# First expert's second product as seven half-size products in four of six token halves

**Profiler page.** How to read it: one execution, slowest core, us unless ns; L and a number is a source line. 1 busy time by engine, 2 the same in 40 slices (tenths; PEclk the granted TensorE clock), 3 DMA queues, 4 the chain that set the end, 5 groups by cost and what they waited for, 6 DMA issues and landing times.

```text
span 797.5 us, 15555 instructions
## 1 busy us (share of the span) xinstructions
PE 790.6 (99%) x6158; PEld 648.5 (81%) x6158; DVE 541.6 (68%) x902; ACT 454.0 (57%) x737; POOL 62.7 (8%) x156
## 2 busy tenths in 40 slices
PE   8999999999999999999999999999999999999998
PEld 5888888888888888888888888888888888888886
DVE  7989988987532646247452336666799698779775
ACT  4768787778453356255464447666645455445453
POOL 1233333222100000000000000000000000000000
PEclk9999999999999999999999999999999999999999
DMA  8846875766848965177674576545923740472002
GB/s 296 308 157 192 260 212 187 229 151 180 267 95 291 329 234 195 43 260 243 225 249 158 211 251 236 182 172 169 387 117 102 270 146 28 146 245 111 26 1 80
DMA packets 79896, 152.34 MB, mean 191 GB/s; under 512 B 6224, under 2 KB 30928, under 8 KB 79824
## 3 DMA queue, kind: packets, MB, share of 16 engines
q1 hardware_dynamic: 79824, 151.35, 56.6%
HBM read 94.70 MB, written 56.62 MB: 190 GB/s over the span
## 4 chain that ended last, share of the span: by engine, by line
PE 98%; DMA 1%; DVE 0%; ACT 0%; SPq 0%; issue 0%
PE hid_a L741 24%; PE hid_b L741 24%; PE scores_ps L741 22%; PE attn_ps L741 14%; PE probs_ps L741 8%; PE attn_ps L734 3%; PE scores_ps L706 2%; PE probs_ps L718 1%; DMA raw<-w_in 1%; DVE w_in_lo L1157 0%; ACT w_in_hi L872 0%; SPq L466 0%; ACT part L872 0%; DVE shifted L1178 0%; DVE unit_max L1175 0%
## 5 line engine op out<-in xcount | busy, mean ns | idle before, releaser
L872 ACT ACTIVATE ring_hi<-g_blk 128x512 fp32r<-128x512 f32 x168 | 105.9, 632 | 107.2 <-PE hid_b L741 40.3
L1157 DVE TENSOR_TENSOR ring_lo<-g_blk,ring_hi 128x512 fp32r<-128x512 f32 x168 | 115.6, 688 | 37.3 <-ACT ring_hi L872 34.1
L1021 ACT ACTIVATE g_out<-g_out 128x512 f32<-128x512 f32 x72 | 45.4, 630 | 71.4 <-DVE g_out L1283 41.1
L741 PE MATMUL scores_ps<-x_op_P_hi,w_hi 128*128 128x512 f32 x144 | 56.1, 390 | 0.0
L741 PE MATMUL scores_ps<-x_op_P_lo,w_hi 128*128 128x512 f32 x144 | 56.0, 389 | 0.0
L741 PE MATMUL scores_ps<-x_op_P_hi,w_lo 128*128 128x512 f32 x144 | 56.0, 389 | 0.0
L741 PE MATMUL hid_b<-ring_hi,w_hi 128*128 128x512 f32 x128 | 49.9, 390 | 0.0
L741 PE MATMUL hid_b<-ring_hi,w_lo 128*128 128x512 f32 x128 | 49.8, 389 | 0.0
L741 PE MATMUL hid_b<-ring_lo,w_hi 128*128 128x512 f32 x128 | 49.8, 389 | 0.0
L1157 DVE TENSOR_TENSOR w_lo<-w_raw,w_hi 128x1792 fp32r<-128x1792 f32 (+2 forms) x24 | 33.6, 1401 | 10.0 <-ACT w_hi L872 9.7
L1157 DVE TENSOR_TENSOR x_op_P_lo<-op_raw,x_op_P_hi 128x1024 fp32r<-128x1024 f32 x21 | 25.7, 1224 | 20.8 <-ACT x_op_P_hi L872 20.6
(11 more groups left out here) (178 smaller groups left out, 2037.8 us busy)
## 6 DMA issues: line engine op xcount, KB each, us to landing
g_scratch<-g_out SPq DMA_DIRECT2D x96, 256.0 KB, 2.7
g_blk<-g_scratch SPq DMA_DIRECT2D x48, 512.0 KB, 7.6
attn_buf<-qk_in SPq DMA_DIRECT2D x32, 440.0 KB, 5.9
attn_buf<-v_in SPq DMA_DIRECT2D x32, 384.0 KB, 3.9
ln_scratch<-lnT SPq DMA_DIRECT2D x24, 512.0 KB, 6.1
w_raw<-w_in SPq DMA_DIRECT2D x16, 512.0 KB, 4.1
ln_even<-ln_scratch SPq DMA_DIRECT2D x12, 512.0 KB, 6.9
ln_odd<-ln_scratch SPq DMA_DIRECT2D x12, 512.0 KB, 6.9
```

Of the source, the lines that this page charges most:

```text
L741: mm = pe.matmul(psum, weights[i], data[j], start=first and n == 0, stop=last and n == 2, skip_group_check=goes_on)
L872: return act.activation(dst, src, ACT.Copy)
L1021: act.activation(x, x, ACT.Prelu, alpha=0.01).then_inc(s_g[q], 1)
L1157: return ve.tensor_tensor(dst, x, hi.bitcast(f32), ALU.subtract)
```

**Timings so far.**

| what | value |
|---|---|
| median of 3 runs | 799.87 us (799.45 to 801.79) |
| span of the profiled execution | 797.5 us |
| TensorE matmul busy | 790.6 us, 99% of the span, 6158 instructions |
| VectorE busy | 541.6 us, 68% |
| ScalarE busy | 454.0 us, 57% |
| GpSimd busy | 62.7 us, 8% |
| TensorE in the chain that ended last | 98% |
| DMA | 152.34 MB, mean 191 GB/s |

**Computes.**

```python
x = attention(q, k, v, mem_k, mem_v)            # 3072 x 512
h = x @ w_in                                    # 512 -> 1024
e = np.exp(h - h_max); sm = e / (e.sum(-1) + 1e-9); solu = h * sm
ln = (solu - mu) / np.sqrt(var + 1e-6) * g_ln   # rows of 1024
x2 = ln @ w_out                                 # 1024 -> 512: the product that the change touches
h2 = x2 @ w2_in; g = np.maximum(0.01 * h2, h2)  # 512 -> 2048
out = g @ w2_out                                # 2048 -> 512
```

**Modification.** Halves 0 and 5 keep the plain product. Halves 1, 2 and halves 3, 4 form two spans; the product of each is computed as seven products of half the rows and half the output blocks, each over two 512-token-wide accumulators. A span's seven products are 14 units of 12 matmuls; a unit takes two row blocks (1024 elements a row) at once, in a ring of three. VectorE forms the sums T3, T2, T4 and T1 of the normalised rows in place (`xt3` and so on). The weights' sums (`xw_*`) are made from a second load of `w_out` in the tail of the first stage. Partial results are kept and added into four output blocks (`keep*`, `c11`, `c22`, `c12`, `c21`) and stored one by one. The second expert's weight groups 2 and 3 are loaded and converted later, partly in that expert's own loop, and its operand P3 too. Excerpt of the diff:

```diff
+X2_SPANS = ((1, 2), (3, 4))
+PLAIN = (0, HALVES - 1)
+
+
+def pair(p, s):
+    return [(p, s, d) for d in range(2)]
+
+
+X2_UNITS = [unit for p, s in (
+    ("P1", 0), ("P2", 0), ("P6", 0), ("P5", 0), ("P7", 0), ("P1", 1), ("P4", 0), ("P3", 0),
+    ("P2", 1), ("P6", 1), ("P5", 1), ("P7", 1)) for unit in pair(p, s)]
+X2_UNITS += [("H", 0, 0), *pair("P4", 1), *pair("P3", 1), *(("H", 0, d) for d in range(1, KM))]
+X2_COUNT = {unit: u + 1 for u, unit in enumerate(X2_UNITS)}
+X2_ALL = len(X2_UNITS)
+X2_SOURCE = dict(P1=(0, 0), P6=(0, 0), P5=(0, 0), P2=(0, KM), P4=(0, KM), P7=(1, 0), P3=(1, KM))
+WIDE_RING = 3
+XW_ORDER = ((1, 0), (0, 0), (1, 1), (0, 1))
...
+W2_BUFFER = (4, 5, 6, 0, 2, 1, 0, 2, 2, 3, 2, 3, 2, 3, 2, 3)
 
 
 def w2_loads(j):
+    if j < 3:
+        return (2, 2, 3)[j]
     return W2_BUFFER[:j + 1].count(W2_BUFFER[j])
+
+
+def w2_signal(j):
+    return min(W2_BUFFER[j], 4)
...
-        ("x2", 0, 2), ("ln_hi", 0, 5), ("solu", 22), ("stats_a", 22), ("ln_lo", 0, 5),
-        ("hidden", 23, 0), ("square", 22), ("ln_hi", 0, 6),
+        ("x2", 0, 2), ("ln_hi", 0, 5), ("solu", 22), ("stats_a", 22), ("ln_lo", 0, 5), ("xw_scale", 0),
+        ("hidden", 23, 0), ("square", 22), ("ln_hi", 0, 6), ("xw_sum", 0),
         ("x2", 0, 3), ("stats", 22), ("ln_lo", 0, 6), ("norm", 22),
-        ("hidden", 23, 1), ("tr", 22), ("ln_hi", 0, 7),
-        ("x2", 0, 4), ("ln_lo", 0, 7),
-        ("hidden", 23, 2), ("ln_hi", 1, 0), ("ln_lo", 1, 0),
-        ("hidden", 23, 3),
-        ("x2", 0, 5), ("neg_max", 23), ("expo1", 23),
-        ("x2", 0, 6), ("ln_hi", 1, 1), ("solu", 23), ("stats_a", 23), ("ln_lo", 1, 1), ("square", 23),
-        ("x2", 0, 7), ("ln_hi", 1, 2), ("stats", 23), ("ln_lo", 1, 2), ("norm", 23),
-        ("x2", 1, 0), ("ln_hi", 1, 3), ("tr", 23), ("ln_lo", 1, 3),
-        ("x2", 1, 1), ("ln_hi", 1, 4), ("ln_lo", 1, 4),
-        ("x2", 1, 2), ("ln_hi", 1, 5), ("ln_lo", 1, 5),
-        ("x2", 1, 3), ("ln_hi", 1, 6), ("ln_lo", 1, 6),
-        ("x2", 1, 4), ("ln_hi", 1, 7), ("ln_lo", 1, 7),
-        ("x2", 1, 5),
-        ("x2", 1, 6),
-        ("x2", 1, 7),
+        ("hidden", 23, 1), ("tr", 22), ("ln_hi", 0, 7), ("xw_scale", 1),
+        ("x2", 0, 4), ("ln_lo", 0, 7), ("xw_sum", 1),
+        ("hidden", 23, 2), ("xs_hi", 0), ("xs_lo", 0),
+        ("hidden", 23, 3), ("load_ln", 2),
+        ("x2", 0, 5), ("neg_max", 23), ("xw_hi", 0), ("xw_lo", 0), ("expo1", 23),
+        ("x2", 0, 6), ("xw_hi", 1), ("solu", 23), ("stats_a", 23), ("xw_lo", 1), ("square", 23), ("xs_hi", 1), ("xs_lo", 1),
+        ("x2", 0, 7), ("stats", 23), ("xw_hi", 2), ("xw_lo", 2), ("norm", 23), ("xw_hi", 3), ("xw_lo", 3), ("tr", 23),
...
+def split(u):
+    return ("xs_hi", u), ("xs_lo", u)
+
+
+X2_STEPS = (
+        (*split(2), ("stage_x2", 0), ("store_x2", 0), ("load_ln", 3), ("load_w2", 0), ("load_w2", 1), ("load_ln", 4)),
+        (*split(3), ("xt3", 0, 0), ("xt3", 0, 1)),
+        (("keep1", 0), ("xt2", 0, 0), *split(4), ("xt2", 0, 1)),
+        (("xt4", 0, 0), *split(5), ("xt4", 0, 1)),
+        (("xt1", 0, 0), ("xt1", 0, 1), *split(6), ("c11", 0), ("store_c", 11, 0)),
+        split(7),
+        (("keep2", 0), *split(8)),
+        split(9),
+        split(10),
+        split(11),
+        (("keep3", 0), *split(12), ("c22", 0), ("store_c", 22, 0)),
+        (*split(13), ("xt3", 1, 0)),
+        (("keep1", 1), *split(14), ("xt3", 1, 1)),
+        (*split(15), ("xt2", 1, 0)),
+        (("c21", 0), ("store_c", 21, 0), ("load_t", 0, 0), ("load_t", 0, 1), *split(16), ("load_ln", 5), ("xt2", 1, 1)),
+        (*split(17), ("xt4", 1, 0)),
+        (("c12", 0), ("store_c", 12, 0), *split(18), ("xt4", 1, 1)),
+        (*split(19), ("xt1", 1, 0)),
+        (("xt1", 1, 1), *split(20), ("c11", 1), ("store_c", 11, 1)),
+        (*split(21), ("t_sums", 0, 0), ("store_t", 0, 0)),
+        (("keep2", 1), *split(22), ("t_sums", 0, 1), ("store_t", 0, 1)),
+        (*split(23), ("load_op", 0, 0), ("load_op", 0, 1), ("load_op", 0, 2)),
+        split(24),
+        split(25),
+        (("keep3", 1), ("c22", 1), ("store_c", 22, 1), *split(26)),
+        (("operand", 0, 0), ("load_op", 0, 3), *split(27)),
+        (("operand", 0, 1), ("load_op", 0, 4), *split(28)),
+        (("c21", 1), ("store_c", 21, 1), ("operand", 0, 2), ("load_op", 0, 5), *split(29)),
+        (("w2_sum", 0), *split(30)),
+        (("load_w2", 2), ("c12", 1), ("store_c", 12, 1), *split(31), ("w2_hi", 0), ("w2_lo", 0), ("operand", 0, 3), ("load_op", 0, 6)),
+        (("operand", 0, 4), ("w2_sum", 1)),
+        (("w2_hi", 1), ("w2_lo", 1), ("operand", 0, 5), ("w2_sum", 2)),
+)
...
+                            sp.wait_ge(s_tr, NT)
+                            sp.wait_ge(s_xw_lo, len(XW_ORDER))
+                            sp.wait_ge(s_ln_lo, K1)
+                        else:
+                            sp.wait_ge(s_xs_lo, x2_done("P3", 0))
...
+                elif j == 2:
+                    sp.wait_ge(s_unit, x2_done("P3", 1))
+                elif j in (3, 5):
+                    sp.wait_ge(s_unit, X2_ALL)
+                    sp.wait_ge(s_x2_out[1], 16)
+                elif j == 4:
...
+            def x2_unit(u):
+                p, s, d = X2_UNITS[u]
+                if d == 0:
+                    if p == "P1" and s == 0:
+                        pe.wait_ge(s_solu, NT - 1)
+                    elif p == "P2" and s == 0:
+                        pe.wait_ge(s_solu, NT)
+                    elif p == "P1" or p == "P5" and s == 0:
+                        pe.wait_ge(s_x2_copy, KM)
+                    elif p == "P2":
+                        pe.wait_ge(s_c[11], 2 * s)
+                    elif p == "P5":
+                        pe.wait_ge(s_c[12], 2 * s)
+                    elif p == "P6":
+                        pe.wait_ge(s_k1, 2 * s + 2)
+                    elif p == "P7":
+                        pe.wait_ge(s_k2, 2 * s + 2)
+                    elif p == "P4":
+                        pe.wait_ge(s_k3, 2 * s + 2)
+                    elif p == "P3":
+                        pe.wait_ge(s_c[22], 2 * s + 2)
+                    elif p == "H":
+                        pe.wait_ge(s_c[21], 2)
+                        pe.wait_ge(s_c[11], 4)
+                if p in ("P6", "P5"):
+                    pe.wait_ge(s_xw_lo, XW_COUNT[d, 0 if p == "P6" else 1])
+                pe.wait_ge(s_xs_lo, u + 1)
+                x = wide[(u + 2) % WIDE_RING]
+                if p == "H":
+                    for m in range(KM):
+                        for k in range(2):
+                            mm = split_product(x2_ps[1][m], [w[:, 2 * d + k, m * P:(m + 1) * P] for w in w_out1],
+                                               [y[:, k, :] for y in x], d == 0 and k == 0, d == KM - 1 and k == 1)
+                else:
+                    weights, first, column = {
+                        "P1": (w_out1, 0, 0), "P2": (w_out1, KM, 0), "P4": (w_out1, KM, QUARTER), "P6": (xw[0], 0, 0),
+                        "P7": (xw[0], 0, QUARTER), "P3": (xw[1], 0, 0), "P5": (xw[1], 0, QUARTER)}[p]
+                    bank = x2_z if p == "P2" else x2_y if p in ("P5", "P3") else x2_x[s]
+                    fresh = p in ("P1", "P2", "P5")
+                    for f in range(2):
+                        place = slice(column + f * P, column + f * P + P)
+                        for k in range(2):
+                            mm = split_product(bank[f], [w[:, first + 2 * d + k, place] for w in weights],
+                                               [y[:, k, :] for y in x], fresh and d == 0 and k == 0, d == 1 and k == 1,
+                                               not fresh)
+                mm.then_inc(s_unit, 1)
...
+            def xw_scale(i):
+                act.wait_ge(s_xw_in[i], 32)
+                for kh in range(2):
+                    for r in range(2):
+                        k = KM * kh + 2 * i + r
+                        x = xw_raw[i][kh][:, r, :]
+                        op = act.activation(x, x, ACT.Copy, scale=g_col[:, k:k + 1])
+                op.then_inc(s_xw_scale, 1)
...
+            def xs_hi(u):
+                p, s, d = X2_UNITS[u]
+                if u == 0:
+                    act.wait_ge(s_values, UNITS)
+                elif u < WIDE_RING:
+                    act.wait_ge(s_x2, (6, 8)[u - 1])
+                else:
+                    act.wait_ge(s_unit, u - WIDE_RING + 1)
+                if p == "H":
+                    h, k = HALVES - 1, 2 * d
+                    act.wait_ge(s_ln_in[h % 2][d], 16 * (h // 2 + 1))
+                else:
+                    th, k = X2_SOURCE[p]
+                    h, k = X2_SPANS[s][th], k + 2 * d
+                    if p in ("P1", "P2", "P3"):
+                        act.wait_ge(s_ln_in[h % 2][k // 2], 16 * (h // 2 + 1))
+                    else:
+                        act.wait_ge(s_xt, xt_count(dict(P6="t2", P5="t1", P7="t3", P4="t4")[p], s, d))
```

(208 more changed lines are left out.)

125 lines of the change are left out of this document (62 added, 63 removed).

**Effect.** The kernel now needs 2.4% more time.

| | before | after |
|---|---|---|
| median | 800.26 us (799.45 to 801.79) | 820.1 us (818.48 to 820.94) |
| span of the profiled execution | 797.5 us | 819.0 us |
| matmuls recorded | 6158 | 6110 |
| from the last hidden matmul to the second expert's first product (x2 stage) | 117.2 us | 127.5 us |
| from there to the last first-layer product of the second expert that goes into `scores_ps` (its loop) | 224.5 us | 234.9 us |

The ratio is 1.024, interval 1.0223 to 1.0257: slower by about 20 us, where 4 us of gain was forecast. The 48 matmuls did go, yet both stages grew by 10 us. The lengths in the last two rows are differences of start times in the two traces.

The account below looks back on a forecast made before the run. TensorE was taken to bound the kernel (98% of the chain that ended last): 10.9 us of matmuls saved less 7.5 us of waits gave 3.4 us, put at 4 us, so 795.9 us, range 791.0 to 800.5.

Parts of the forecast that it names:

- the sum of waits: TensorE waits in both spans and the next stage, forecast at 7.5 us in all, against 10.9 us of matmuls removed.
- The matmuls saved: Output products on TensorE: 384 matmuls before, 336 after; 48 x 0.2267 = 10.9 us leave the bounding engine.
- The chain of sums in the first span: VectorE's preparation and sums T3, T2, T4, T1 delay TensorE: unit 4 by 3.3 us, unit 5 about 1, unit 6 about 2.2.
- 0.5 us in the second span: Allowance for TensorE waits in the second span, whose sums are spread one to a unit: 0.5 us.
- the way to a slower result: One late load (raw weights in the tail, or later second-expert weights) blocks in-order ScalarE and VectorE: 8 us more, 803 us.
- 0.5 us for late weight conversions: Allowance for TensorE waits on late weight conversions in the next stage, the second expert: 0.5 us.
- the chance of slower (0.12): Whole kernel: chance 0.12 of slower by over 0.3%, beside 0.70 for faster and 0.18 for within 0.3%.

**Why the prediction was wrong.**

The forecast was 795.9 us: 10.9 us of matmuls saved, less 7.5 us of TensorE waits, rounded up to a gain of 4 us. The step that failed is the sum of waits. It had nothing for transfers that are issued too late, and 0.5 us for the second expert, where the runs showed 21.3 us. The change made the kernel slower mainly because transfers at three places are issued too late in a list that is taken in order, each place holding ScalarE or VectorE while everything behind it in their lists, and so TensorE, waits. With the raw `w_out` loads alone moved ahead the kernel took 811.05 us; with only the loads of the second expert's weight groups 6 and 7 one iteration earlier, 810.33 us; with only the last half's load behind the store of a result block, 815.92 us; with all three 798.78 us, against 820.1 us for the change and 800.7 us for the kernel before. So 21.3 us of the change's time are these three places, and with them mended it gains 1.9 us (ratio 0.9976, interval 0.9964 to 0.9988).

1. **The matmuls saved: right.** The forecast took 48 x 0.2267 = 10.9 us off. 48 fewer are in the trace, and with the transfers at the three places moved the stage from the last hidden product to the second expert lasted 113.1 us: 117.2 before, - 10.9, + 6.8 us of waits.

2. **The chain of sums in the first span: right in kind and in total, with some luck.** The forecast gave VectorE's sums T3, T2, T4, T1 and the preparation before them 6.5 us of TensorE waits, plus 0.5 us in the second span. What stays once the transfers are mended is 6.8 us in the stage. It lies otherwise, though: unit 4 waited 1.7 us where 3.3 were forecast, unit 5 0.6 instead of 1.0, unit 6 1.7 instead of 2.2, and unit 2, which had no term, 1.0 us. Durations of 1.22 and 1.06 us, taken from operations of the same shape in the kernel before, came out as 1220 and 1060 ns.

3. **The tail of the first stage: the first missing term.** The sum left out the wait for the raw weights and named it only as the way to a slower result. ScalarE waited 10.3 us for them, since they were issued from 206.3 us on, landed after some 8 to 11 us, and ScalarE reached its step on them at 206.4. Moving these loads alone took 9.0 us off. The material was there: the issues of that stretch and their places in the list of steps can be set against when each step is due.

4. **The buffers of a result block: the second missing term.** ScalarE's copy of P6 in the second span waited 6.4 us for a 256 KB store which was issued behind 2 MB of operands and 2 MB of rows. With the rows behind the store the kernel took 4.2 us less.

5. **"0.5 us for late weight conversions": mis-sized by nearly 10 us.** The loop of the second expert grew from 224.5 to 234.9 us. It was not the conversions' work, as supposed, but two loads issued in the iteration that consumes them: VectorE waited 5.65 and 4.6 us, and TensorE 4.6 and 1.5 us behind it. With both loads one iteration earlier and the same conversions in place, the loop takes 225.9 us. The 1.4 us that remain are what this term should have held; which of the moved conversions or loads cause them stays open.

6. **Half speed behind a gap: not in the forecast at all.** Between 196 and 440 us of the changed kernel TensorE's late starts add up to 31.4 us, and 7.4 us of these are matmuls 0.43 us apart, the lower of the two levels (1.2 GHz), which stood behind gaps of 2.5, 3.05, 3.25 and 5.04 us between starts; gaps of 2.04 and 2.11 us had none behind them, nor had one of 2.95 us in the run with the sum T3 on GpSimd. The page "TensorE: Matmul & The Clock Gate" of the Trainium skill, section "HAM oscillation — how this bites in real kernels", says that waits which leave TensorE idle put it back to the lower clock; this trace agrees for the longer gaps. With two of the gaps filled by useless matmuls, those behind both ran at full speed. The kernel was expected to gain 4.6 us and took 1.6 us less, within the scatter; by the traces 3.9 us were gained at the two places and 2.6 us lost again to later waits and new half speed.

7. **The risk was named and priced too low.** The forecast gave as the strongest way to slower that one late load blocks everything behind it, with 8 us more of waits and 803 us. That was the right kind, but one occurrence was priced and three were there. The change moved many loads and stores in one queue and shared many buffers, so the chance of slower (0.12) was far too low.

**What to carry to other kernels.**

When a change puts more work in front of a bounding engine, averages and durations give only one term. For every step that waits for a transfer, also set the time at which the list issues it, plus its landing time with what is ahead of it in the queue, against the time at which the waiting engine reaches the step; an engine that takes steps in order passes such a wait on to everything behind it. Stores belong in that list, since they free buffers. A rewrite that takes 1.4% off the bounding engine (here 10.9 of 797.5 us) is worth little until these places are right: here moving five load steps in the lists was worth 21.3 us, eleven times the 1.9 us that the mended change gained.

**What the runs showed of the hardware.**

- Two-input sums on GpSimd hold up two-input operations on VectorE. With the sum T3 of the first span computed on GpSimd, two VectorE operations took 2.18 and 3.38 us beside it in place of 1.22, and ended 1.08 and 1.09 us after one of its sums had. The sum of 1024 elements took about 3.35 us on GpSimd (6.70 for two) with VectorE busy beside it, against about 1.2 us on VectorE; what it takes alone no run shows. The page "Perfetto Trace Analysis", section "Optimizing Scalar/DVE Operations", of the Trainium skill warns that the two share a read port of the on-chip memory, so that moving work between them may not help; this trace agrees that it did not, with 800.71 us against 798.68 and 797.70 us without the move. That the port is the reason no run here shows.
- The half speed behind a gap is a cost of its own: about 1.6 us more behind the gaps of 2.5 to 3.25 us between TensorE starts (seven or eight matmuls at 0.43 us), 2.4 us behind the one of 5.04 us (twelve). It is not simply added to the waits that follow: with two gaps filled, the traces show 3.9 us gained there and 2.6 us lost again right behind.
- A 256 KB store, 2.0 us from issue to landing at best in this stage, took up to 12.0 us when it was issued right behind loads.
